# The first pair of an attention and MLP kernel: block-matrix load of w_phi, two projections in a row, maximum by head

## What was changed

The host lays w_phi out as a 128 x 256 block matrix, which one DMA brings into a part of x_sum. ACT writes w_bd_hi from it, and DVE w_bd_lo, ahead of its split of k. ACT runs an exponential of one element first. The first q is split by ACT and POOL instead of DVE. The first q projection writes a PSUM region of its own and follows the first k projection directly. The maximum and subtraction of the first k are done head by head, each head with its own semaphore. The unread multiplications use a zeroed tile first (11 instead of 7, from the start) and follow the q projection (6 instead of 10).

```diff
+            w_bd = x_sum[:, 0, 0, 0:2 * feat]
+        first_q_ps = qn_ps[:, 4 * BANK - s_tiles * 2 * feat:4 * BANK]
...
         def _(pool):
-            nc.gpsimd.memset(w_bd_hi[:, :].bitcast(F32), 0.0).then_inc(w_bd_zero, 1)
-            nc.gpsimd.memset(w_bd_lo[:, :].bitcast(F32), 0.0).then_inc(w_bd_zero, 1)
+            nc.gpsimd.memset(k_phi[:, 0, 0, 0, :], 0.0).then_inc(warm_zero, 1)
...
+            split_lo(0, 1)
             split_lo(1, 0)
...
         def _(act):
-            for h in range(2):
-                act.dma_start(w_twice[h * head_dim:(h + 1) * head_dim, :], w_phi[:, :]).then_inc(const_in, 16)
+            act.dma_start(w_bd[:, :], w_phi[:, :]).then_inc(const_in, 16)
...
+            act.wait_ge(warm_zero, 1)
+            nc.scalar.activation(u[0:1, 0, 0:1], k_phi[0:1, 0, 0, 0, 0:1], ACT.Exp)
+            act.wait_ge(const_in, 16)
+            nc.scalar.activation(w_bd_hi[:, :], w_bd[:, :], ACT.Copy).then_inc(w_bd_hi_ok, 1)
+            act.wait_ge(q_in, 16)
+            nc.scalar.activation(qk_hi[:, 1, 0:seq], qk_raw[:, 1, :], ACT.Copy).then_inc(first_q_hi, 1)
             k_features(0)
...
+            def subtract_first_max():
+                def heads(ap):
+                    return ap.rearrange("p (t h) f -> p t h f", h=2)
+                proj = heads(proj_ps[0:S_TILE, 0:s_tiles * 2 * feat].rearrange("p (a f) -> p a f", f=feat))
+                dve.wait_ge(proj_ok, 1)
+                for h in range(2):
+                    top = row_max[:, 0, h * s_tiles:(h + 1) * s_tiles]
+                    nc.vector.tensor_reduce(top, proj[:, :, h, :], AX_X, ALU.max, apply_absolute_value=True
+                                            ).then_inc((first_max_ok, max_ok)[h], 1)
+                    dve.wait_ge((first_max_ok, max_ok)[h], 1)
+                    nc.vector.tensor_tensor(heads(u[:, :, :])[:, :, h, :], proj[:, :, h, :],
+                                            top.unsqueeze(2).to_broadcast([S_TILE, s_tiles, feat]),
+                                            ALU.subtract).then_inc((first_u_ok, u_ok)[h], 1)
...
-            split_first(0)
-            dve.wait_ge(const_in, 32)
-            dve.wait_ge(w_bd_zero, 2)
-            for h in range(2):
-                rows, cols = slice(h * head_dim, (h + 1) * head_dim), slice(h * feat, (h + 1) * feat)
-                nc.vector.tensor_copy(w_bd_hi[rows, cols], w_twice[rows, :]).then_inc(w_bd_hi_ok, 1)
-            for h in range(2):
...
-                nc.vector.tensor_tensor(w_bd_lo[rows, cols], w_twice[rows, :],
-                                        w_bd_hi[rows, cols].bitcast(F32), ALU.subtract).then_inc(w_bd_ok, 1)
-            split_first(1)
+            dve.wait_ge(w_bd_hi_ok, 1)
+            nc.vector.tensor_tensor(w_bd_lo[:, :], w_bd[:, :], w_bd_hi[:, :].bitcast(F32), ALU.subtract
+                                    ).then_inc(w_bd_ok, 1)
+            split_first()
             pair(0, first=True)
...
                 project(p, 0)
-                if first:
-                    warm_up(WARM_UP)
-                else:
+                if not first:
                     transpose_q(p - 1, 1)
                     numerators(p - 1, 0)
                     numerators(p - 1, 1)
                 project(p, 1)
-                if not first:
+                if first:
+                    warm_up(WARM_UP)
+                else:
                     transpose_x(p - 1)
...
+            pe.wait_ge(warm_zero, 1)
+            for _ in range(FIRST_WARM_UP):
+                nc.tensor.matmul(qT_ps[:, 0:P], k_phi[:, 0, 0, 0, :], k_phi[:, 0, 0, 0, :], start=True, stop=True)
+            pe.wait_ge(w_bd_ok, 1)
+            pe.wait_ge(pads_ok, 6)
             pe.wait_ge(ident_ok, 2)
-            warm_up(WARM_UP - 3)
-            pe.wait_ge(w_bd_ok, 2)
-            pe.wait_ge(pads_ok, 6)
```

More of the change, by code:

```diff
@@ L19 @@
 ONES_COLS = 32
-WARM_UP = 10
+FIRST_WARM_UP = 11
+WARM_UP = 6
 A_COLS = 2 * P
@@ L101, in build @@
     n_pairs, _, _, seq = qk.shape
-    head_dim, feat = w_phi.shape
+    head_dim, feat = (n // 2 for n in w_phi.shape)
     s_tiles = v.shape[3]
@@ L147, in build @@
             k_phi = sb("k_phi", [S_TILE, 2, s_tiles, 2, feat])
-            w_twice = sb("w_twice", [P, feat])
             w_bd_hi = sb("w_bd_hi", [P, 2 * feat], F32R)
@@ L157, in build @@
             kv_ps = ps("kv_ps", [P, 512])
-            qT_ps = ps("qT_ps", [P, 2 * 512])
-            num_ps = ps("num_ps", [P, 2, 512])
+            qn_ps = ps("qn_ps", [P, 4 * BANK])
         sb, ps = sb_in(ctx), ps_in(ctx)
@@ L182, in build @@
         d_loaded = [sem("d_loaded%d" % n) for n in range(RING)]
+        warm_zero = sem("warm_zero")
         ident_ok = sem("ident_ok")
         pads_ok = sem("pads_ok")
-        w_bd_zero = sem("w_bd_zero")
         w_bd_hi_ok = sem("w_bd_hi_ok")
         w_bd_ok = sem("w_bd_ok")
+        first_u_ok = sem("first_u_ok")
+        first_max_ok = sem("first_max_ok")
+        first_q_hi = sem("first_q_hi")
+        first_k_lo = sem("first_k_lo")
         qk_hi_ok = sem("qk_hi_ok")
@@ L233, in build @@
         block = ctx.enter_context(nc.Block())
+        w_bd = x_sum[:, 0, 0, 0:2 * feat]
         xT_v = xT[:, :].rearrange("p (k t) -> p k t", k=k_tiles)
+        qT_ps = qn_ps[:, 0:2 * BANK]
+        num_ps = qn_ps[:, 2 * BANK:4 * BANK].rearrange("p (h n) -> p h n", h=2)
+        first_q_ps = qn_ps[:, 4 * BANK - s_tiles * 2 * feat:4 * BANK]
         def tiles_of(ps):
@@ L282, in load_qk @@
                 for w, arrived in enumerate((k_in, q_in)):
-                    if used(2 * p):
-                        sp.wait_ge(qk_lo_ok, 2 * (p - 1) + w + 1)
+                    if used(2 * (p - 1) + w):
+                        sp.wait_ge(qk_lo_ok, 2 * (p - 1) + w)
+                    elif used(2 * p):
+                        sp.wait_ge(first_k_lo, 1)
                     sp.dma_start(qk_raw[:, w, :], qk[bass.ds(p, 1), :, w, :].rearrange("a p s -> p (a s)")
@@ L304, in load_raw_down @@
                 if q == 0:
-                    sp.wait_ge(qk_lo_ok, 2 * n_pairs)
+                    sp.wait_ge(qk_lo_ok, 2 * n_pairs - 1)
                 else:
@@ L396, in split_lo @@
             def split_lo(p, w):
-                pool.wait_ge(qk_hi_ok, 2 * p + w + 1)
+                if used(2 * p):
+                    pool.wait_ge(qk_hi_ok, 2 * p + w)
+                else:
+                    pool.wait_ge(first_q_hi, 1)
                 nc.gpsimd.tensor_tensor(qk_lo[:, w, 0:seq], qk_raw[:, w, :], qk_hi[:, w, 0:seq].bitcast(F32),
@@ L472, in _ @@
         def _(act):
-            for h in range(2):
-                act.dma_start(w_twice[h * head_dim:(h + 1) * head_dim, :], w_phi[:, :]).then_inc(const_in, 16)
+            act.dma_start(w_bd[:, :], w_phi[:, :]).then_inc(const_in, 16)
             def k_features(p):
                 for h in range(2):
-                    if h == 0:
+                    if h == 0 and not used(2 * p):
+                        act.wait_ge(first_u_ok, 1)
+                    elif h == 0 or not used(2 * p):
                         act.wait_ge(u_ok, 2 * p + 1)
@@ L701, in split_hi, with split_first @@
                 nc.vector.tensor_copy(qk_hi[:, w, 0:seq], qk_raw[:, w, :]).then_inc(qk_hi_ok, 1)
[L703 to L709, removed]
+            def split_first():
+                dve.wait_ge(k_in, 16)
+                nc.vector.tensor_copy(qk_hi[:, 0, 0:seq], qk_raw[:, 0, :]).then_inc(qk_hi_ok, 1)
+                dve.wait_ge(qk_hi_ok, 1)
+                nc.vector.tensor_tensor(qk_lo[:, 0, 0:seq], qk_raw[:, 0, :],
+                                        qk_hi[:, 0, 0:seq].bitcast(F32), ALU.subtract).then_inc(first_k_lo, 1)
+            def subtract_first_max():
[11 more added lines that the diff above has]
+                                            ALU.subtract).then_inc((first_u_ok, u_ok)[h], 1)
             def subtract_max(p, w):
                 n = 2 * p + w + 1
-                proj = proj_ps[0:S_TILE, 0:s_tiles * 2 * feat].rearrange("p (a f) -> p a f", f=feat)
+                of = proj_ps[:, 0:s_tiles * 2 * feat] if used(2 * p) else first_q_ps
+                proj = of[0:S_TILE, :].rearrange("p (a f) -> p a f", f=feat)
                 dve.wait_ge(proj_ok, n)
@@ L749, in pair @@
             def pair(p, first=False, final=False):
-                subtract_max(p, 0)
+                if first:
+                    subtract_first_max()
+                else:
+                    subtract_max(p, 0)
                 if not first:
@@ L861, in keep_bank @@
                                       ).then_inc(out_dve, 1)
-            split_first(0)
-            dve.wait_ge(const_in, 32)
-            dve.wait_ge(w_bd_zero, 2)
-            for h in range(2):
-                rows, cols = slice(h * head_dim, (h + 1) * head_dim), slice(h * feat, (h + 1) * feat)
-                nc.vector.tensor_copy(w_bd_hi[rows, cols], w_twice[rows, :]).then_inc(w_bd_hi_ok, 1)
-            for h in range(2):
```

(20 more changed lines are left out.)

## What the kernel has to compute

```python
def phi(x):
    proj = np.einsum('bhsd,df->bhsf', x, w_phi)
    proj = proj - np.max(np.abs(proj), axis=-1, keepdims=True)
    return np.concatenate([np.exp(proj), np.exp(-proj)], axis=-1)
q_p, k_p = (phi(q), phi(k))
kv = np.einsum('bhsf,bhsd->bhfd', k_p, v)
z = np.sum(k_p, axis=2)
num = np.einsum('bhsf,bhfd->bhsd', q_p, kv)
den = np.einsum('bhsf,bhf->bhs', q_p, z)[..., None] + 1e-06
attn = num / den
# rows of attn, laid out as tokens, go through the two layers
h = x @ w_in;  x = np.where(h > 0, h, exp(min(h, 0)) - 1) @ w_out
h = x @ w_in2; x = (h * np.clip(h + 3, 0, 6) / 6) @ w_out2
```

## Baseline

| what | value |
|---|---|
| median of 3 runs | 998.4 us (997.58 to 999.42) |
| profiled execution, its own time | 999.27 us |
| its span in the profile | 997.5 us |
| PE busy | 985.1 us (99%) |
| DVE, ACT, POOL busy | 535.3, 411.2, 118.0 us |
| PE's longest waits: identity matrix at the start; DVE's w_bd_lo; DVE's u before the q projection | 2.0; 0.8; 0.5 us |
| all waits of PE on other engines in the profile | 8.1 us |
| granted TensorE clock, every stretch of the first 40 us | 1.00 |
| load of k for the first pair landed, DVE began its split | 3.81 us |
| PE's first product of the identity; first product of the first projection | 2.03; 6.14 us |

### Its profile

One profiled execution on the slowest core, in us unless ns is written; L12 is line 12 of the kernel. 1 busy time (PEld: TensorE's weight loads), 2 busy tenths in 40 slices (PEclk: granted clock), 3 DMA queues, 4 the chain that ended last, 5 costly groups with the idle time before them and its releaser, 6 DMA issues.

```text
span 997.5 us, 15776 instructions
## 1 busy us (share of the span) xinstructions
PE 985.1 (99%) x6354; PEld 929.1 (93%) x6354; DVE 535.3 (54%) x630; ACT 411.2 (41%) x554; POOL 118.0 (12%) x83
## 2 busy tenths in 40 slices
PE   8999999999999999999999999999999999999998
PEld 8999999998899999999999989999999999999997
DVE  5566666665757644355353577665643335333332
ACT  2444445554553533324332346445443334433322
POOL 1221275550000110001100011000110000100000
PEclk9999999999999999999999999999999999999999
DMA  2322221255575675445363434765874653637311
GB/s 76 103 68 71 71 70 46 65 212 201 204 270 212 273 282 225 162 186 201 147 233 139 178 138 153 266 245 223 314 277 177 265 194 156 231 125 288 133 69 64
DMA packets 43573, 174.92 MB, mean 175 GB/s; under 512 B 21376, under 2 KB 21504, under 8 KB 31232
## 3 DMA queue, kind: packets, MB, share of 16 engines
q1 hardware_dynamic: 43360, 174.11, 46.8%
q10 hardware_dynamic: 160, 0.07, 0.0%
HBM read 123.31 MB, written 50.86 MB: 175 GB/s over the span
## 4 chain that ended last, share of the span: by engine, by line
PE 93%; DVE 3%; ACT 1%; DMA 1%; issue 1%; SPq 0%; ACTq 0%; DVEq 0%
PE out_ps L1057 39%; PE up_ps L1031 34%; PE kv_ps L967 7%; PE num_ps L990 6%; PE proj_ps L942 5%; PE qT_ps L979 1%; PE qT_ps L1000 1%; DMA qk_raw<-qk 1%; DVE g_lo L820 0%; ACT g_hi L565 0%; DMA w_twice<-w_phi 0%; DVE t_up L812 0%; DVE u L724 0%; DVE row_max L716 0%; ACT t_up L553 0%
## 5 line engine op out<-in xcount | busy, mean ns | idle before, releaser
L1031 PE MATMUL up_ps<-xo_hi,w_ring 128*128 128x384 f32 x1344 | 375.5, 336 | 4.3 <-DVE h_up L842 2.4
L1057 PE MATMUL out_ps<-g_hi,d_ring 128*128 128x512 f32 (+1 forms) x1536 | 332.2, 338 | 0.0
L1057 PEld LDWEIGHTS out_ps<-g_hi,d_ring 128*128 128x128 f32 x1536 | 253.1, 188 | 26.8
L1031 PEld LDWEIGHTS up_ps<-xo_hi,w_ring 128*128 128x128 f32 x1344 | 246.3, 188 | 10.7 <-issue 6.6
L1031 PE MATMUL up_ps<-xo_lo,w_ring 128*128 128x384 f32 x672 | 225.9, 336 | 0.0
L1057 PE MATMUL out_ps<-g_lo,d_ring 128*128 128x512 f32 (+1 forms) x768 | 198.1, 339 | 0.0
L572 ACT ACTIVATE taps<-up_ps 128x384 f32<-128x384 f32 x144 | 70.8, 491 | 199.6 <-PE up_ps L1031 198.8
L1057 PEld LDWEIGHTS out_ps<-g_lo,d_ring 128*128 128x128 f32 x768 | 131.2, 188 | 17.1
L1031 PEld LDWEIGHTS up_ps<-xo_lo,w_ring 128*128 128x128 f32 x672 | 126.2, 188 | 4.5
L820 DVE TENSOR_TENSOR g_lo<-t_up,g_hi 128x1536 fp32r<-128x1536 f32 x48 | 84.4, 1759 | 45.4 <-ACT g_hi L565 45.4
L427 POOL TENSOR_TENSOR xo_lo<-x_sum,xo_hi 128x768 fp32r<-128x768 f32 x14 | 27.7, 1982 | 570.7 <-ACT xo_hi L522 570.7
(11 more groups left out here) (76 smaller groups left out, 931.8 us busy)
## 6 DMA issues: line engine op xcount, KB each, us to landing
w_ring<-up_split SPq DMA_DIRECT2D x32, 1792.0 KB, 8.0
d_ring<-down_split SPq DMA_DIRECT2D x32, 1024.0 KB, 8.0
up_split<-w_ring SPq DMA_DIRECT2D x16, 1792.0 KB, 6.7
down_split<-d_ring SPq DMA_DIRECT2D x16, 1024.0 KB, 8.9
qk_raw<-qk SPq DMA_DIRECT2D x32, 288.0 KB, 4.3
w_raw<-w_up SPq DMA_DIRECT2D x16, 512.0 KB, 8.9
d_raw<-w_down SPq DMA_DIRECT2D x16, 512.0 KB, 6.8
v_ones<-v SPq DMA_DIRECT2D x32, 145.0 KB
```

Of the source, the lines that this page charges most:

```text
L1031: last = nc.tensor.matmul(up_ps[:, bank, 0:HALF], w_ring[:, q % RING, s, cols], o[:, b, k, :], start=(first and m == 0), stop=(m == 5), sk ...
L1057: last = nc.tensor.matmul(out_ps[:, at:at + piece.stop - piece.start], d_ring[:, q % RING, s, r, cols], g[:, q % 2, r, piece], start=(i == ...
```

## Timing with the edit

The kernel needs nearly the same time, 0.18% less.

The changed kernel takes 996.18 us (median of 18 runs, 995.61 to 998.37), the kernel before in the same measurement 998.07 us (18 runs, 996.94 to 1000.06): ratio 0.9982, 95% interval 0.9975 to 0.9988, or 1.9 us less. The profiled execution took 997.61 us, with a span of 995.8 us. The span of before was 997.5 us, at a time of 999.27 us.

A forecast was written before the change was run, and what follows sets the result against it. PE, busy 99% of the span, bounds the kernel, so only an earlier first pair or less idle counts. A 0.4 us later start, 1.5 us from pace and a shorter chain end kv_ps 3.1 us earlier: 995.3 us, range 993.7 to 997.4.

The forecast's parts named there:

- Late start: Start of the first k projection: behind the weight's landing, k split and subtraction, near 6.5 instead of 6.14 us, a 0.4 us loss.
- Fast pace of the k projection as a gain of 1.5 us: First k projection: with PE running without a gap from about 1.1 us, 15 products take 2.02 instead of 3.56 us.
- Chain from u to kv_ps: First pair after k projection: head 0 of u near 10.1, exponentials near 11.4, kv_ps ends near 16.2 instead of 19.36 us.
- Nearly all reaches the end: After kv_ps: the next pairs' loads shift with it, later PE is the bound, so nearly all 3.1 us reach the end.
- more than 0.2% faster: Whole kernel time: the outcome called faster, chance 0.75, against within 0.2% at 0.21 and slower at 0.04.

## Review

### Why the prediction was right in its range and wrong in one step

**The main cause.** The changed kernel is 1.9 us faster (998.07 to 996.18 us) mainly because of the first pair's chain between the k projection and kv_ps. The q projection no longer waits for k's subtraction, and one head's exponentials start before the other head's maximum. In the profile before and the first one of the changed kernel that stretch shrank from 5.21 to 3.26 us. With the q projection alone put back behind the subtraction (10 unread products ahead of it, as before), the changed kernel took 997.88 us, 1.7 us more, and its chain had the 2.01 us of that projection ahead of kv_ps again. With the maximum alone put back to full width it took 998.77 us, and the chain got 1.3 us longer. The kernel before, measured beside these two, took 998.63 us: the ratios to it, 0.9994 (0.9985 to 1.0004) and 1.0002 (0.9993 to 1.0012), show no gain left with either part alone. By these ratios the two steps back cost 1.2 and 2.0 us. The early exponential of one element, the split of q by ACT and POOL and the load of the block matrix were not undone one by one. Up to the end of kv_ps the two profiles leave them little room: the later start of the k projection (0.64 us lost), the projection itself (0.04 gained), the stretch behind it (1.95 gained) and kv_ps (0.23 lost) make up the 1.12 us.

**At equal pace the chain is worth about 1.3 us.** With few unread products in both kernels, so that both have a slow k projection (3.51 and 3.56 us), the changed kernel took 997.81 and the one before 999.16 us: 1.35 us. With a fast one in the profiles of both, the kernel before given three more unread products took 997.87 us, the changed kernel beside it 996.60: 1.3 us. With more unread products in the changed kernel too (14 instead of 11, measured apart) the ratios to the kernel before are 0.9978 and 0.9990, which is 1.2 us. The remaining 0.6 us of the 1.9 is inside the interval of the measurement (1.2 to 2.5 us). Part of it may be a different share of executions with an early pace: this was not settled, since the pace was seen only in the profiled executions, one or two of each kernel.

**Late start: right.** The forecast had the k projection begin near 6.5 instead of 6.14 us, because k's split now stands behind w_bd_lo. It began at 6.78 and 6.41 us in two profiles, as w_phi landed at 4.57 and 4.20 us. With the split put ahead again it began at 6.06 us.

**Fast pace of the k projection as a gain of 1.5 us: this step failed.** The forecast took 3.56 us from the profile before, 2.02 us from products of the same profile that ran fast at 12.89 us, and credited the difference to a longer row of unread products without a gap. There was a gap: the unread products ended at 6.06 us, the k projection began at 6.78. And in the profile before the pace had changed at about 10.6 us, in the middle of the ten unread products between the two projections. The changed kernel's own first profile has 3.52 us, its second 2.03 us. The kernel before, given 10 instead of 7 unread products, shows 1.78 us and took 997.87 us; its own fastest executions (996.94 us and up) are no slower than that. The changed kernel's two profiles show that the pace is a state of an execution, not of the edit; that the kernel before as it stands meets the early one too is read from these times, not seen in a profile of it. The profile before happened to show a late one (999.27 us, over its median), and the forecast compared it with an early one of the changed kernel. The granted clock could not warn of it: it reads 1.00 over products 0.21 us apart. By their spacing they ran at 256 columns in 0.213 us, that is 1.2 per ns, the lower of TensorE's two levels (1.2 GHz), and later 0.12 us apart, 2.1 per ns, near the upper (2.4 GHz).

The Trainium skill, page "TensorE: Matmul & The Clock Gate", section "Part 1: The HAM clock gate", says that the monitor which sets the clock looks at TensorE's activity in windows that run free of the kernel's start, so that the moment of the change differs between runs of one kernel. The traces agree that it differs, with 10.3 and about 4.5 us in the two profiles of the changed kernel and about 5 to 6.8 us in four others with the same first products. The same section of the Trainium skill puts the difference between runs at 500 ns to either side. The two profiles of the changed kernel are 5.8 us apart, so the spread measured here is far larger, and the measurement decides.

**Chain from u to kv_ps: right, a little short.** The forecast had 0.75 us for each half-width maximum and subtraction; they took 0.84 and 0.83 us in the second profile of the changed kernel. It had kv_ps end near 16.2 us. In that profile, at the pace that the forecast assumed, kv_ps ended at 16.37 us.

**"Nearly all reaches the end": half right.** In the first profile it did: 1.12 us at kv_ps became 1.71 at the end. When kv_ps ended at 16.37 us, in the second profile, 2.99 us before that of the profile before, the span shrank by only 2.2 us (995.3 against 997.5). The third pair's k was issued behind the raw MLP weights and landed 6.29 us later. VectorE casts it ahead of the second pair's q maximum and subtraction, and TensorE waited 1.2 us for their result. In the kernel with 14 first products, where kv_ps ended at 16.35 us and that transfer took 5.11 us, the span was 994.1 us: 3.4 us less. So how much of the gain arrives also depends on a transfer whose length differs from execution to execution.

**Sum.** Forecast 995.3 us, 3.1 us less than the 998.4 it started from; measured 996.18, 1.9 us less. The forecast put most weight on more than 0.2% faster, and the ratio is 0.18% with an interval on both sides of that line. The 1.5 us for the pace is the mis-sized term; between kernels at equal pace it is zero. Without it the forecast gain is 1.6 us, between the 1.3 us at equal pace and the 1.9 us of the medians. That the measured time lies in the stated range of 993.7 to 997.4 us is owed in part to the width of that range, and in part to luck: half of the forecast gain had no ground.

### What to carry to other kernels

One profile shows one execution. Before a gain is worked out from it, see where its own time lies among the measured ones, and compare products with products at the same spacing. A pace that changed anywhere from 4.5 to 10.3 us in one kernel cannot be credited to an edit on the word of one profile of each; between kernels whose profiles show the same pace, slow or fast, the comparison came out at 1.2 to 1.35 us. When a chain has two steps that hide each other (here the q projection and the exponentials), undo each alone: with either one put back no gain over the kernel before could be told. Where the span left behind a fixed point is the same in every kernel (here 963.5 us from the third pair on), the whole study can be read from the few us ahead of it.

### What the hardware showed unexpectedly

- The same instructions from 1.00 us on gave a fast pace at anything from about 4.5 to 10.3 us in six profiles, and the granted clock of the profile read 1.00 from the start to beyond the change. Five us of unread products without a break (1.00 to 6.06 us) did not ensure it: in the one late profile of the six a gap of 0.72 us followed, and the next 15 products were still 0.213 us apart. In the kernel with k's split ahead of w_bd_lo the same five us were followed by the projection without a gap, and the pace changed at about 6.8 us. Gaps of 0.6 to 1.1 us that came behind the change (three profiles) left the pace fast. With no gap, or one of 0.20 us (k split first, 14 products), none of 19 executions was over 997.1 us, and 8 of the changed kernel's 28 were. That agrees with a gap that matters only where the pace has not changed yet, but the time of an execution also holds the third pair's transfer, so the 8 are not all shown to be late ones.
- With k's maximum at full width, the granted clock of the profiled execution went down to 0.50 at about 15 us, after TensorE had been busy again since 13.28 us, and came back at about 21.5 us, though it had been idle for only 1.5 us just before 13.28 and 1.1 us before its k projection. kv_ps took 7.18 instead of 4.69 us, and three of that kernel's ten executions had the lower mean clock of 0.996. The kernel with the late q projection had an idle time of 1.23 us just before its q projection and kept its clock.
